# A delta-rule recurrence in chunks: another order of TensorE's groups, and of ScalarE's copies and loads

## The chip, the cores and the metric

The kernel runs on one core of a Trainium2 chip. The metric is the device time of one execution in microseconds. TensorE (PE), VectorE (DVE), ScalarE (ACT), GpSimd (POOL) and the DMA queues (issued here from SyncE, SP, and from ScalarE) run side by side and meet at semaphores. The text calls the groups of TensorE instructions by the functions that issue them.

## The reference

Three parts follow one another: a recurrence over 768 steps for 4 batches and 8 heads of width 40, then a mixture of 8 experts with the best two of each token, then a feed-forward layer. The change is in the first alone:

```python
for t in range(S):                       # S = 768, D = 40
    y[:, :, t] = einsum('bhd,bhde->bhe', rt, state)
    Sa = einsum('bhde,bhe->bhd', state, at)
    state = state * wt[:, :, None, :] - einsum('bhd,bhe->bhde', Sa, bt) \
            + einsum('bhd,bhe->bhde', vt, kt)
# x = y as rows (3072 x 320): experts (two of 8, 320 -> 1024 -> 320), then 320 -> 2048 -> 320
```

## The kernel before

`stage_a` computes the recurrence. The 768 steps are cut into 24 chunks of 32 (index k); four chunks make a super-chunk of 128 steps (index s), here called a round: rounds 0 to 5, and c = k mod 4 is the chunk's place in it (first to fourth). Within a chunk the 32 steps are solved at once: the effect of `a` and `b` on each other is a triangular matrix, whose inverse VectorE computes for a whole round ahead, and everything else is matrix products on TensorE for 32 pairs of batch and head.

One chunk on TensorE, in the order before (L703 to L779):
- `first` (L528): a times the state, into PSUM banks 4 and 5, on top of `lkv` (L537: k-gram times v), which was issued at the end of the chunk before; so was `gv` (L546), the gram of v and r, into bank 4
- `gram_of(0)` (L697): half of a later round's grams, `lk` (L568) or `lb` (L558), into banks 6 and 7
- `turn_S` (L595) transposes the state into banks 2 and 3; in a first chunk four products carry the state into banks 0 and 1 (L718); `grow_K` (L627) adds v times k to the state
- `solve` (L602) applies the inverse TT, into bank 7; `gram_of(1)`, into banks 4 and 5
- for the output y of the chunk before, k-1: `read_S` in two halves (L617), `add_B` (L646), `add_K` in two halves (L655), with `turn_P` (L612), `tok` (L578), `rows` (L587) and the two halves of `grow_B` (L636) in between
- `gp` (L665) into banks 6 and 7, then `lkv` and `gv` of the next chunk

The small groups `first`, `gv`, `read_S`, `add_K` and `grow_B` work on tiles of 32 or 40 rows and as many columns of the array; the profile shows each float32 product as two matmuls. `tok` is issued once in first and fourth chunks and twice in third ones (`TOKS`, L93); second chunks have `rows` four times instead, from round 1 on. Grams end with chunk 17.

ScalarE follows the same order (L463 to L514) with copies from PSUM: Xs, GvT, gram 0 (four copies), S0, PTs, gram 1, Pn, tok, rows, the new state S0T, then `chunk(k + 2)` (L432), which issues the six DMAs of the chunk after next, and last Gpb (L513), the copy of `gp`. GpSimd masks LkT, GvT and Gpb (L246 to L258), and multiplies decays into AT, BT and KT (L225 to L243). `add_B` needs the masked Gpb, and the next chunk's `gram_of(0)` waits for the copy Gpb to leave banks 6 and 7 (L711).

VectorE (L375 to L399) runs the inverse of round s+1 as single steps between the other work: 14 half steps in the first chunk of a round, 12, 18 and then all that are left (`steps`, L382). Ahead of each chunk's steps it writes y of the chunk two before (`y_out`, L349), which waits for the second half of `add_K`:

```python
dve.wait_ge(q["p_y"], k + 1)     # L351, in y_out(k); raised by add_K(k, 1), L663
```

So the many steps of a fourth chunk stand behind `y_out` of the round's second chunk, and `decay` (L342), which gives `first` of the next round its state, behind the last step. At i == 8 of a first chunk `suffix` waits for the load P, of a second one `prefix` for the load U. SP's queue (L198 to L218) writes the inverse to DRAM, reads it back in two layouts (Lt, TT), and then loads the next round (`wide`, L126: P, AT, BT, KT) and, behind `y_out`, its U (`decays`, L132).

The order on all engines is written out by hand; semaphore counts in the code hold it together. `before(k)` (L102) is the number of gram copies done before chunk k.

## Time and profile before

| | |
|---|---|
| three timed runs | 1625.28, 1632.70, 1630.61 us; median 1630.61 |
| profiled execution | 1626.74 us, span of its records 1625.0 us |
| TensorE | 1313.9 us busy (81%), granted clock 0.87 over the span |
| VectorE, ScalarE, GpSimd | 921.0 (57%), 653.4 (40%), 315.4 us (19%) |
| recurrence | first chunk from 94 us, last rows of y at 636 us |
| starts of rounds 0 to 5 | 94.0, 201.3, 291.3, 389.0, 477.9, 556.3 us |

The profile was taken in one execution, and times within it are microseconds from its start. The page gives sums over the span; the recurrence has to be looked at alone, by stretches. "PEclk" is the share of full speed that TensorE's clock was granted: 1.00 is 2.4 GHz, 0.50 is 1.2 GHz. In rows in order of time, neighbouring instructions of one line are merged (x16), and brackets hold the idle time ahead of them with the work that ended it; "issue" means that no wait is seen. Small groups of different lines overlap in such rows.

### The profile page before, as it was taken

The numbers are of one execution on the slowest core, as the hardware profiler recorded it, in microseconds if no ns is written. First come the engines' busy times: TensorE is split into PE (matmuls) and PEld (weight loads), VectorE is DVE, ScalarE is ACT, GpSimd is POOL, SyncE is SP. The second block draws the span as 40 slices with busy tenths as digits, with TensorE's granted clock in tenths as the row PEclk, the third lists the DMA queues.
The fourth block names the chain that finished last, engine by engine and source line by source line (L and its number), as shares of the span: only waits on it lengthen the run. The fifth ranks groups of instructions, "written<-read, shape, count | busy, mean of one in ns | idle before, by whom it ended". The sixth has DMA issues, their size and how long they took to land. (4 is left out here: it accounts for less than half of the span.)

```text
span 1625.0 us, 40719 instructions
## 1 busy us (share of the span) xinstructions
PE 1313.9 (81%) x16814; PEld 1194.8 (74%) x16814; DVE 921.0 (57%) x1547; ACT 653.4 (40%) x1451; POOL 315.4 (19%) x255
## 2 busy tenths in 40 slices
PE   0546869798789895005999999999993999999998
PEld 0435758586677684005999999999993889889887
DVE  4575939555683502505777877777772453544533
ACT  0422434334344232204666666766661333323332
POOL 1332425241332110660000000000003210110000
PEclk9985877758687876557999999999996999999999
DMA  8577272624532212736667677677662110110000
GB/s 182 116 245 167 57 154 55 156 66 94 136 76 57 57 49 87 245 121 212 217 222 253 212 231 246 210 241 237 207 207 61 45 37 13 50 41 8 16 17 17
DMA packets 168287, 208.01 MB, mean 128 GB/s; under 512 B 86984, under 2 KB 138312, under 8 KB 164656
## 3 DMA queue, kind: packets, MB, share of 16 engines
q1 hardware_dynamic: 126532, 153.16, 32.5%
q0 software_dynamic: 9088, 36.05, 6.6%
q10 hardware_dynamic: 32540, 16.92, 4.2%
q8 instruction: 103, 1.69, 0.4%
q14 instruction: 24, 0.20, 0.0%
HBM read 163.75 MB, written 42.34 MB: 127 GB/s over the span
## 5 line engine op out<-in xcount | busy, mean ns | idle before, releaser
L331 DVE TENSOR_TENSOR prod<-Tl,Lt 128x1 f32<-128x1 f32 (+30 forms) x186 | 150.0, 807 | 40.1 <-DMA Lt<-lscr 33.9
L1241 DVE TENSOR_TENSOR gf<-psM,low 128x512 f32<-128x512 f32 x96 | 66.4, 691 | 179.0 <-ACT low L1279 179.0
L1084 PE MATMUL psE<-w2h,hh 128*128 128x320 f32 x496 | 155.7, 314 | 0.0
L1279 ACT ACTIVATE low<-psM 128x512 f32<-128x512 f32 x96 | 57.5, 599 | 242.2 <-PE psM L1337 242.2
L1086 PE MATMUL psE<-w2h,hl 128*128 128x320 f32 x496 | 153.3, 309 | 0.0
L1085 PE MATMUL psE<-w2l,hh 128*128 128x320 f32 x496 | 153.2, 309 | 0.0
L1069 PE MATMUL psE<-xh,w1h 128*128 128x256 f32 x496 | 141.2, 285 | 5.6 <-DVE w1l L974 5.6
L1070 PE MATMUL psE<-xl,w1h 128*128 128x256 f32 x496 | 141.1, 284 | 0.0
L1071 PE MATMUL psE<-xh,w1l 128*128 128x256 f32 x496 | 141.0, 284 | 0.0
L974 DVE TENSOR_TENSOR w2l<-w2t,w2h 128x320 fp32r<-128x320 f32 x248 | 122.2, 493 | 11.9 <-ACT w2h L969 11.9
L1316 PE MATMUL psM<-woh,gh 128*128 128x320 f32 x384 | 119.9, 312 | 2.9 <-DVE gl L974 2.3
L1141 DVE SCALAR_TENSOR_TENSOR hl<-psE,hh 128x256 fp32r<-128x256 f32 x248 | 105.3, 424 | 26.9 <-ACT hh L1110 3.6
L1318 PE MATMUL psM<-woh,gl 128*128 128x320 f32 x384 | 118.7, 309 | 0.0
L1317 PE MATMUL psM<-wol,gh 128*128 128x320 f32 x384 | 118.5, 309 | 0.0
L1110 ACT ACTIVATE hh<-psE 128x256 fp32r<-128x256 f32 x248 | 95.3, 384 | 53.3 <-PE psE L1073 52.1
L1156 POOL DMA_DIRECT2D ysort<-ys x31 | 22.3, 719 | 480.4 <-DVE ys L1148 480.4
L969 ACT ACTIVATE w2h<-w2t 128x320 fp32r<-128x320 f32 x248 | 114.8, 463 | 0.5
L974 DVE TENSOR_TENSOR w1l<-w1t,w1h 128x1024 fp32r<-128x1024 f32 (+1 forms) x93 | 108.1, 1218 | 2.1
L258 POOL TENSOR_TENSOR Gpb<-Gpb,neg_m 128x1024 f32<-128x1024 f32 x24 | 59.4, 2476 | 225.2 <-ACT Gpb L406 225.2
L1069 PEld LDWEIGHTS psE<-xh,w1h 128*128 128x128 f32 x496 | 95.9, 193 | 6.0 <-issue 6.0
L1051 PE MATMUL psE<-ident,xs 128*128 128x128 f32 x186 | 26.0, 277 | 89.7 <-DMA w1t<-in_w_dram 89.7
L335 DVE TENSOR_REDUCE Tl<-prod 128x1 f32<-128x1 f32 (+30 forms) x186 | 93.6, 503 | 5.8
(171 smaller groups left out, 3319.8 us busy)
## 6 DMA issues: line engine op xcount, KB each, us to landing
w2t<-in_w_dram SPq DMA_DIRECT2D x31, 1280.0 KB, 6.2
w1t<-in_w_dram SPq DMA_DIRECT2D x31, 1024.0 KB, 8.2
w1t<-in_w_dram SPq DMA_DIRECT2D x62, 256.0 KB, 8.6
xsort<-xT POOLq DMA_DIRECT2D x1, 9920.0 KB, 35.9
xs<-xsort SPq DMA_DIRECT2D x31, 320.0 KB, 5.7
ysort<-ys POOLq DMA_DIRECT2D x31, 320.0 KB, 4.1
P<-in_wR_dram SPq DMA_DIRECT2D x6, 838.5 KB
U<-in_wE_dram SPq DMA_DIRECT2D x6, 838.5 KB
```

The costliest lines, as they stand in the source:

```text
L331: mark(nc.vector.tensor_tensor(prod[:, 0:t, 0:t], Tl[:, 0:t, CH - t:CH], Lt[:, t:t + 1, CH - t:CH].to_broadcast([128, t, t]), ALU.mult))
L969: return nc.scalar.activation(hi, src, ACT.Copy)
L974: return nc.vector.tensor_tensor(lo, src, hi.bitcast(F32), ALU.subtract)
L1069: mm(o, w1h[:, j, fs], xh[:, p, j, :], start=(j == 0), stop=False)
L1070: mm(o, w1h[:, j, fs], xl[:, p, j, :], start=False, stop=False)
L1071: mm(o, w1l[:, j, fs], xh[:, p, j, :], start=False, stop=False)
L1084: mm(o, hh[:, f, sl], w2h[:, f, :], start=(f == 0), stop=False)
L1085: mm(o, hh[:, f, sl], w2l[:, f, :], start=False, stop=False)
L1086: m = mm(o, hl[:, f, sl], w2h[:, f, :], start=False, stop=(f == NF - 1))
L1316: mm(o, gh[:, f % 4, sl], woh[:, f, :], start=(f == 0), stop=False)
L1317: mm(o, gh[:, f % 4, sl], wol[:, f, :], start=False, stop=False)
L1318: m = mm(o, gl[:, f % 4, sl], woh[:, f, :], start=False, stop=(f == NF - 1))
```

## The change

- TensorE: `gv` of a chunk moves from the end of the chunk before to its own chunk, behind `turn_P`. `add_B` comes between the halves of `read_S`; `gram_of(1)` moves from behind `solve` to behind the second half of `grow_B`, and uses banks 6 and 7 like `gram_of(0)`. The second half of `read_S` and the first of `add_K` follow it. `gp` now waits for the copies of gram 1, and the second half of `add_K` comes behind `gp`.
- ScalarE: the copies follow that order (GvT behind Pn, gram 1 behind S0T), and `chunk(k + 2)` is issued behind the copy Gpb. That copy waits for `add_B` of the chunk before (`o_y`) in place of `add_K` (`p_y`).
- `first` waits for `lkv` by a new semaphore, `o_X`. Before the loop the banks of the grams alternate as they did.

```diff
             def gram(dst, n, done):
                 act.wait_ge(q["p_G"], n + 1)
-                bank = 6 - 2 * (n % 2)
+                bank = 6 if n >= 12 else 6 - 2 * (n % 2)
...
                 copy(Xs[:, :, :, :].rearrange("p h b d -> p h (b d)"), ps[:, 4:6, 0:160], "a_X")
-                act.wait_ge(q["p_Gv"], k + 1)
+                gram_of(0)
+                act.wait_ge(q["p_Str"], k + 1)
                 if k >= 2:
                     act.wait_ge(q["p_y"], k - 1)
-                copy(GvT[:, k % 2, :, :, :].rearrange("p h b t -> p (h b t)"), ps[:, 4, 256:512], "a_gv")
-                gram_of(0)
-                act.wait_ge(q["p_Str"], k + 1)
                 copy(S0[:, k % 2, :, :].rearrange("p (i g) m -> p i (g m)", i=2), ps[0:EP, 2:4, 0:4 * EP], "a_S0")
                 act.wait_ge(q["p_PT"], k + 1)
                 if k:
                     act.wait_ge(q["p_Gp"], k)
                 copy(flat(PTs[:, :, :]), ps[0:EP, 7, :], "a_PT")
-                gram_of(1)
                 act.wait_ge(q["p_P"], k + 1)
                 if k:
                     act.wait_ge(q["p_S"], k)
                 for x in range(2):
                     copy(Pn[:, :, x, :], ps[:, 6, 0:4 * EP].rearrange("p (g m) -> p g m", g=4)[:, :, 64 * x:64 * x + D],
                          "a_Pn" if x else None, scale=-1.0)
+                act.wait_ge(q["p_Gv"], k + 1)
+                copy(GvT[:, k % 2, :, :, :].rearrange("p h b t -> p (h b t)"), ps[:, 4, 256:512], "a_gv")
                 if s + 1 < NS_ and TOKS[c]:
                     tok(s + 1, TOKS[c][0])
                 if c == 1 and s:
...
                     act.wait_ge(q["p_S"], k + 1)
                     copy(S0T[:, :, :, 0:D].rearrange("p (i h) b d -> p i (h b) d", i=2),
                          ps[0:EP, 0:2, 0:320].rearrange("p i (g d) -> p i g d", d=D), "a_S")
+                gram_of(1)
                 if s + 1 < NS_ and len(TOKS[c]) > 1:
                     tok(s + 1, TOKS[c][1])
                 if c == 1 and s:
                     rows(s - 1, 2)
                     rows(s - 1, 3)
+                act.wait_ge(q["p_Gp"], k + 1)
+                if k:
+                    act.wait_ge(q["o_y"], 4 * k - 2)
+                copy(Gpb[:, :, :, :].rearrange("p (i x) h m -> p x i (h m)", x=2),
+                     ps[:, 6:8, :].rearrange("p x (i m) -> p x i m", i=2), "a_Gp")
                 if k + 2 < NK:
                     chunk(k + 2)
-                act.wait_ge(q["p_Gp"], k + 1)
-                if k:
-                    act.wait_ge(q["p_y"], k)
-                copy(Gpb[:, :, :, :].rearrange("p (i x) h m -> p x i (h m)", x=2),
-                     ps[:, 6:8, :].rearrange("p x (i m) -> p x i m", i=2), "a_Gp")
...
                 for p in range(2):
                     for h in range(4):
-                        mm(ps[Z_[h], 4 + p, 0:NB * D], LkT[:, s % 2, c, p, h, :], Vd[:, k % 2, p, h, :],
-                           start=True, stop=False, skip_group_check=True)
+                        m = mm(ps[Z_[h], 4 + p, 0:NB * D], LkT[:, s % 2, c, p, h, :], Vd[:, k % 2, p, h, :],
+                               start=True, stop=False, skip_group_check=True)
+                m.then_inc(q["o_X"], 1)
...
             pe.wait_ge(q["a_G"], 12)
             lkv(0)
-            gv(0)
             for k in range(NK + 1):
...
                     if grams(k) and c < 2:
-                        lk(s + 1, 2 * c + i)
+                        lk(s + 1, 2 * c + i, 6)
                     elif grams(k):
-                        lb(s + 2, 2 * (c - 2) + i)
+                        lb(s + 2, 2 * (c - 2) + i, 6)
 
...
-                    pe.wait_ge(q["p_Gv"], k + 1)
+                    pe.wait_ge(q["o_X"], k + 1)
                     first(k)
...
                     pe.wait_ge(q["a_X"], k + 1)
                     pe.wait_ge(q["a_G"], before(k) + (1 if grams(k) else 0))
                     solve(k)
-                    pe.wait_ge(q["a_gv"], k + 1)
-                    gram_of(1)
                 if k:
                     if k < NK:
                         pe.wait_ge(q["a_S0"], k + 1)
                     else:
                         pe.wait_ge(q["v_y"], k - 1)
                     read_S(k - 1, 0)
-                    pe.wait_ge(q["o_y"], 4 * k - 3)
-                    read_S(k - 1, 1)
+                    pe.wait_ge(q["g_gp"], k)
+                    add_B(k - 1)
                 if k < NK:
                     pe.wait_ge(q["a_PT"], k + 1)
                     turn_P()
-                if k:
-                    pe.wait_ge(q["g_gp"], k)
-                    add_B(k - 1)
-                if k < NK:
+                    gv(k)
+                    pe.wait_ge(q["a_Pn"], k + 1)
+                    pe.wait_ge(q["o_S"], 2 * k + 1)
+                    grow_B(k, 0)
+                    pe.wait_ge(q["a_gv"], k + 1)
                     if s + 1 < NS_ and TOKS[c]:
-                        pe.wait_ge(q["a_G"], before(k + 1))
                         tok(s + 1, TOKS[c][0])
                     if c == 1 and s:
-                        pe.wait_ge(q["a_G"], before(k + 1))
                         pe.wait_ge(q["v_y"], 4 * s)
                         rows(s - 1, 0)
                         rows(s - 1, 1)
-                    pe.wait_ge(q["a_Pn"], k + 1)
-                    pe.wait_ge(q["o_S"], 2 * k + 1)
-                    grow_B(k, 0)
+                    pe.wait_ge(q["o_S"], 2 * k + 2)
+                    grow_B(k, 1)
+                    gram_of(1)
                 if k:
+                    pe.wait_ge(q["o_y"], 4 * k - 3)
+                    read_S(k - 1, 1)
                     pe.wait_ge(q["g_gv"], k)
                     pe.wait_ge(q["o_y"], 4 * k - 1)
                     add_K(k - 1, 0)
                 if k < NK:
-                    pe.wait_ge(q["o_S"], 2 * k + 2)
-                    grow_B(k, 1)
+                    if s + 1 < NS_ and len(TOKS[c]) > 1:
+                        pe.wait_ge(q["a_tok"], 4 * (s + 1) + TOKS[c][0] + 1)
+                        tok(s + 1, TOKS[c][1])
+                    if c == 1 and s:
+                        pe.wait_ge(q["a_row"], 4 * (s - 1) + 2)
+                        rows(s - 1, 2)
+                        rows(s - 1, 3)
+                    pe.wait_ge(q["a_G"], before(k + 1))
+                    gp(k)
                 if k:
                     pe.wait_ge(q["o_y"], 4 * k)
                     add_K(k - 1, 1)
-                if k == NK:
-                    break
-                if s + 1 < NS_ and len(TOKS[c]) > 1:
-                    pe.wait_ge(q["a_tok"], 4 * (s + 1) + TOKS[c][0] + 1)
-                    tok(s + 1, TOKS[c][1])
-                if c == 1 and s:
-                    pe.wait_ge(q["a_row"], 4 * (s - 1) + 2)
-                    rows(s - 1, 2)
-                    rows(s - 1, 3)
-                gp(k)
                 if k + 1 < NK:
-                    pe.wait_ge(q["a_G"], before(k + 1))
                     if s + 1 < NS_ and TOKS[c]:
                         pe.wait_ge(q["a_tok"], 4 * (s + 1) + TOKS[c][-1] + 1)
                     if c == 1 and s:
                         pe.wait_ge(q["a_row"], 4 * s)
                     lkv(k + 1)
-                    gv(k + 1)
```

## Rows read from the trace of the kernel before

**Rows 1.** First line of the page.
```profile
span 1625.0 us, 40719 instructions
```

**Rows 2.** Table by stretch: us; busy us and instructions of each engine; clock; DMA.
```profile
201.30:291.30 90.00, 71.99 (x1860) 60.10 (x1860) 59.50 (x83) 34.78 (x92) 31.14 (x20) 0.79 0.46 109
291.30:389.00 97.70, 82.77 (x1860) 69.29 (x1861) 57.21 (x83) 34.37 (x91) 31.83 (x20) 0.70 0.42 101
389.00:477.80 88.80, 74.12 (x1860) 61.17 (x1860) 59.65 (x82) 34.46 (x91) 30.79 (x20) 0.77 0.47 103
...
144.00:636.00 492.00, 418.19 (x10555) 348.74 (x10544) 273.82 (x391) 177.68 (x461) 152.59 (x97) 0.76 0.37 86
```

**Rows 3.** VectorE in order of time: start us, us, instruction, [idle before, releaser].
```profile
180.28 0.69 DVE L357 TENSOR_TENSOR xT<-psA,U 104x512 f32<-104x512 f32 x1
...
269.92 0.68 DVE L357 TENSOR_TENSOR xT<-psA,U 104x512 f32<-104x512 f32 x1
...
290.48 0.81 DVE L344 TENSOR_TENSOR S0T<-psA,Wend 104x640 f32<-104x640 f32 x1
...
365.45 0.69 DVE L357 TENSOR_TENSOR xT<-psA,U 104x512 f32<-104x512 f32 x1 [6.11 <-PE psA L661]
...
456.88 0.69 DVE L357 TENSOR_TENSOR xT<-psA,U 104x512 f32<-104x512 f32 x1 [0.33 <-PE psA L661]
```

**Rows 4.** TensorE in order of time, chunks 5, 6 to 7, and 9.
```profile
233.55 2.08 PE L574 MATMUL psA<-AT,KT 40*128 40x128 f32 x15 [5.57 <-issue]
...
269.16 0.51 PE L661 MATMUL psA<-GvT,Kk 32*40 32x32 f32 x31
269.60 0.58 PE L582 MATMUL psA<-ident,BT 104*128 104x104 f32 x4
...
270.46 1.16 PE L668 MATMUL psA<-RT,PTs 40*128 40x128 f32 x16
271.56 0.75 PE L543 MATMUL psA<-Vd,LkT 128*32 128x160 f32 x16
272.24 0.76 PE L554 MATMUL psA<-RT,VT 40*32 40x32 f32 x64
273.28 0.77 PE L533 MATMUL psA<-S0T,AT 40*32 40x40 f32 x64 [0.28 <-PE psA L554]
275.86 1.44 PE L564 MATMUL psA<-BT,AT 40*128 40x128 f32 x16 [1.81 <-ACT Gpb L406]
...
321.49 1.65 PE L599 MATMUL psA<-ident,S0T 104*128 104x104 f32 x8 [0.72 <-DVE xT L357]
...
326.73 1.93 PE L609 MATMUL psA<-TT,Xs 128*40 128x128 f32 x16 [1.30 <-issue]
```

**Rows 5.** ScalarE and its DMA queue in order of time, end of chunk 14.
```profile
457.83 0.32 ACTq L438 DMA_DIRECT2D RT<-in_rE_dram  x1
...
461.28 1.02 ACT L406 ACTIVATE Gpb<-psA 128x1024 f32<-128x1024 f32 x1 [2.65 <-issue]
...
464.12 1.54 ACT L406 ACTIVATE LbS<-psA 32x256 f32<-32x256 f32 x4 [1.21 <-PE psA L564]
```

**Rows 6.** Waits of TensorE, 144 to 636 us: total, times, longest.
```profile
PE psA L533 <- issue: 15.8, 8, 5.1
...
PE psA L564 <- ACT Gpb L406: 5.9, 6, 1.8
...
PE psA L574 <- ACT Gpb L406: 4.4, 3, 2.0
...
PE psA L599 <- ACT Gpb L406: 2.4, 4, 1.0
```

**Rows 7.** Table by stretch, as rows 2, of short stretches.
```profile
249.20:262.80 13.60, 13.13 (x216) 10.93 (x216) 13.26 (x14) 5.09 (x14) 13.42 (x8) 0.50 0.27 71
...
276.50:280.00 3.50, 3.50 (x28) 2.75 (x26) 3.43 (x3) 2.37 (x5) 3.05 (x2) 0.51 0.01 3
321.50:358.20 36.70, 34.41 (x514) 29.66 (x516) 23.46 (x38) 11.29 (x32) 16.51 (x10) 0.50 0.34 83
```

More of the change, by code:

```diff
@@ L88, in stage_a @@
                  "z_v z_g e_A e_B e_K v_P v_U v_end v_dve v_inv v_y v_S "
-                 "o_S o_y p_X p_Gv p_G p_Str p_P p_tok p_rows p_PT p_S p_y p_Gp "
+                 "o_S o_X o_y p_X p_Gv p_G p_Str p_P p_tok p_rows p_PT p_S p_y p_Gp "
                  "a_X a_gv a_G a_S0 a_Pn a_tok a_row a_PT a_S a_Gp g_lk g_gv g_gp").split()
@@ L556, in gv, with lb @@
                 m.then_inc(q["p_Gv"], 1)
-            def lb(s, c):
-                bank = 6 - 2 * (c % 2)
+            def lb(s, c, bank):
                 pe.wait_ge(q["e_A"], 2 * s + c // 2 + 1)
@@ L566, in lb, with lk @@
                 m.then_inc(q["p_G"], 1)
-            def lk(s, c):
-                bank = 6 - 2 * (c % 2)
+            def lk(s, c, bank):
                 pe.wait_ge(q["e_A"], 2 * s + c // 2 + 1)
@@ L676, in _ @@
                     pe.wait_ge(q["a_G"], c - 1)
-                lb(0, c)
+                lb(0, c, 6 - 2 * (c % 2))
             for c in range(4):
                 pe.wait_ge(q["a_G"], 4 + c - 1)
-                lk(0, c)
+                lk(0, c, 6 - 2 * (c % 2))
             pe.wait_ge(q["a_G"], 8)
@@ L689, in _ @@
                     pe.wait_ge(q["a_G"], 8 + c - 1)
-                lb(1, c)
+                lb(1, c, 6 - 2 * (c % 2))
             pe.wait_ge(q["a_G"], 12)
             lkv(0)
-            gv(0)
             for k in range(NK + 1):
```

## The prediction

> **What bounds the kernel now.** I read the page first, then a table by stretch, the waits, and at last the order of time on VectorE, TensorE and ScalarE. The change touches only the recurrence, which is about 540 of the 1625.0 us; everything after 636 us keeps its instructions [rows 1, 2]. In the loop TensorE is busy 418 of 492 us at 0.76 of its clock [rows 2], so it looks like the bound. It is so only in part. The loop takes 90.0, 97.7 and 88.8 us for three of its rounds of four chunks, though their TensorE work is the same x1860 [rows 2].
>
> What paces a round is VectorE's inverse. In round 1 the decay that stands behind it starts at 290.48 us and takes 0.81, and first() of chunk 8 waits for it; I call its end, 291.3, the handover. Working back, VectorE spends the 19.9 us before the decay on the inverse without idling, from the end of y_out(5), 269.92 + 0.68 [rows 3]. y_out(5) needs the last add_K of chunk 5, which in the kernel before ends in chunk 6 at 269.16 + 0.51 = 269.67 [rows 4]. In round 3 the same y_out waited 0.33 us for it, in round 0 it came without a wait, in round 2 it waited 6.11 us [rows 3]. So three rules set a round:
> - from handover to turn_S of the second chunk: VectorE and DMAs (tscr, Lt, 16 TT issues, P, suffix, y_out), about 30 us: from the handover at 291.3 to 321.49, where turn_S of chunk 9 has waited 0.72 us for y_out [rows 4];
> - from there to the last add_K of that chunk, in the third: TensorE, 235.6 (end of the gram at 233.55) to 269.67 = 34.1 us in round 1, 321.49 to 365.4 = 43.9 in round 2, where y_out waited for it. VectorE got to y_out(5) at 269.92, so TensorE's slack there was 0.25 us [rows 3, 4];
> - from there to the handover: 21.0 us of VectorE, against 18 to 19 that TensorE would need. The last chunk of a round has 2 to 3 us to spare.
>
> Only the middle stretch, and rounds 4 and 5 where no P and U are loaded, answer to TensorE.
>
> **The change part by part.** Durations are of one execution, whose own time is 1626.74 us for a span of 1625.0.
>
> *Chunk loads behind the copy of Gp.* Six DMAs hold ScalarE from 457.83 to 461.2 in chunk 14, 3.4 us, and Gpb's copy stands behind them: it starts at 461.28, though gp() takes only some 1.1 us of that time [rows 4, 5]. TensorE waits for that copy 5.9 + 4.4 + 2.4 = 12.7 us in 13 places [rows 6]. In the new order the copy (1.02 us) starts when gp() ends, while TensorE has add_K, lkv and first() (0.35 + 0.7 + 0.9) to do: the wait goes. What is late next is what now stands behind the loads on ScalarE: Xs (the copy between those at 461.28 and 464.12, some 0.4) and gram 0 (1.54). After gp() they end at 1.1 + 3.5 + 0.4 + 1.5 = 6.6 to 7.0 us; at full clock TensorE reaches solve() after 0.35 + 0.7 + 0.2 + 0.7 + 1.1 + 0.9 + 1.2 = 5.1 us, so it stalls up to 1.9 there (0.8 where the S0 products stand between); at half clock it needs nearly twice as long and stalls nothing. The loads themselves are wanted a chunk later, at 14 us or more: nothing on the path, bounded by 0 and, if they land late as P does, by one stall like those below.
>
> *Value gram in its own chunk.* gv (0.76 at full clock, [rows 4]) leaves the place before first() and runs behind turn_P. It takes the same time; it covers the copies of Pn, so grow_B does not wait; GvT's copy, about as long as Xs's, then keeps the next group waiting some 0.2. first() still waits for the product before it, now lkv, 0.2 as before.
>
> *Gram 1 late and in banks 6 and 7.* gp() now waits for ScalarE's four copies of gram 1 (1.54 us like those at 464.12, behind the copy of S0T). After gram 1 TensorE has read_S 1 and add_K 0 (two quarters of small groups, 0.75) and in the third chunk tok (269.60 to 270.46, 0.86): the copy lands some 2.2 after gram 1, so gp() waits 0.6 in a third chunk and 1.5 in a fourth, first or the very first second one. With rows() in between (second chunks from round 1 on), none.
>
> *add_K(k-1, 1) behind gp(k).* This is the edit that reaches the path, since y_out waits for it. In the middle stretch of a round the last add_K now stands behind a second value gram (+0.76), the second tok (+0.86), gp() (+1.1) and its wait (+0.6), 3.3 in all [rows 4]; against that go the wait for Gpb (0.3 to 0.8 in third chunks; the longest of rows 6 is 2.0) and the drain between the halves of read_S (0.2). Sum +2.4 to +2.8 us for the stretch at the same clock.
>
> *The clock.* The granted clock is 0.51, the 1.2 GHz level, over the 3.5 us after 276.5, behind a 1.81 us wait for Gpb; at that level a gram took 2.08 us (233.55), and gp(), as many products of the same width, 1.16 at the higher one [rows 4, 7]. The other drop is in second chunks with rows(): rows, four small groups, rows, and then half the clock from 249.2 to 262.8 [rows 7]. The new order still puts gv, grow_B, rows and grow_B together, a little sooner, so gram 1 and the second rows may run at half: each of these then takes nearly twice its time, gram 1 and gp() 0.9 us more each. The old stretch already had half of that. I take +1.5 (bounds -1 to +2.4).
> The Trainium skill (TensorE: Matmul & The Clock Gate, "Why this matters for your kernels") asks for no idle gaps between bursts of matmuls because the clock falls after them. Here the trace agrees with its 1.81 us case. By that rule alone each of the 13 waits removed would give back its low stretch, some 2 us, 26 us in all; by the rows above most of those stand where VectorE paces, and the stalls at solve() and gp() may take their place.
>
> *Stalls called "issue".* Inside groups of equal small products TensorE stands still, 5.57 us after one product of the gram before 233.55, and first() lost 15.8 us so in all [rows 4, 6]. The change has the same instructions, with shorter runs of small ones. I take -1 us on the path (bounds 0 and -8, half of first()'s).
> The Trainium skill (Runtime: NRT & Kernel Launch, "Instruction fetch mechanics") says that fetching is hidden by the pace of issue; the 5.57 us inside one group speak against that, if fetching is their cause, which no row shows. By the page this term is 0.
>
> **The sum, by rounds.** What counts is how far the middle stretch ends behind VectorE's own arrival.
> - Round 0: VectorE goes on with y_out(1) at 180.28 without a wait; I take TensorE as just in time. Second chunk without rows: +2.4.
> - Round 1: TensorE 269.67 + 2.6 + 1.5 = 273.8 against 269.92: +3.9; if the stalls before turn_S of chunk 5 shrink, near 0. I take +3.
> - Round 2: chunk 9 ran wholly at half clock (321.5 to 358.2: 0.50, [rows 7]) after a stall of 1.30 us just ahead of solve() [rows 4]. A new order need not have it there: stretch 38 to 39.5 instead of 43.8, and the last chunk without its 2.3 us stall: -6 (bounds -9 and +3).
> - Round 3: y_out waited 0.33 us already, so the whole +2.4 shows, less the longer Gpb wait that goes: +2.
> - Round 4: middle stretch +4 (no grams, so no wait at gp()), first chunk without its Gpb wait, the longest (2.0): +2.
> - Round 5 and the end: of the three waits of turn_S for Gpb (2.4 us) some 2 go, about 1.3 at solve() come in two chunks, the end hangs as before on gp, Gpb, mask_gp, add_B: 0.
> - Spread of small groups: -1 on the path.
>
> Together +2.4 + 3 - 6 + 2 + 2 + 0 - 1 = +2.4; with gram 1's wait at gp() in the first chunk of round 4 (1.5 us, not hidden) about +4. Against 1626.74 that is 1630.7. The three runs have a median of 1630.61, 3.9 above the profiled one, and a new kernel will be timed as they were: 1634.
>
> **Rivals.**
> - *Faster: the clock stays up.* If the removed 12.7 us of waits and the split runs of small products keep TensorE at full clock, rounds 2, 4 and 5 gain (9, 6 and 5 us), round 3 and the start 0, since VectorE paces them. -18 with no cost elsewhere: 1613. For it: [rows 6, 7]. Against: the stretches of 30 and 21 us do not move.
> - *Slower: y_out released late in every round.* The middle stretch ends 5 us later in all five rounds (+2.6 from the order, +2.4 from an earlier fall of the clock in second chunks), and round 2's half-clock chunk comes back in some form. 5 x 5 = +25: 1656. It decides from the point where TensorE's last add_K ends more than the 0.25 us behind VectorE's arrival that round 1 has now. For it: 0.25 us of slack in round 1, 0.33 us of wait in round 3 [rows 3, 4]; against: TensorE's slack if its stalls before turn_S shrink.
> - *Slower: ScalarE sets the chunk.* Stalls of 1.9 us at solve() and 1.5 at gp() at full clock, each a place where the clock can fall. In the third chunks of five rounds and the six chunks of rounds 4 and 5 without rows: 11 x 1.2 = +13: 1644.
> - That the wait for Gpb does not go: only if another copy is late on ScalarE; then the first term is 0 and the result +6, within my forecast.
>
> **How the numbers follow.** Forecast 0.45, the faster rival 0.22, the two slower ones 0.20 and 0.13. A measurement of this kernel can tell about 0.5%, 8 us, from no change; the forecast's own range, 1622 to 1643, lies within that but for its edge, and so: faster 0.22, same 0.45, slower 0.33. The range for 8 in 10 goes to the two far rivals without their ends: 1614 to 1655.
>
> **What would show it.** After the change: no TensorE wait for Gpb's copy; ScalarE's DMA issues behind it; short idle of TensorE before solve() that names Xs or the gram copies, and before gp() one that names gram 1's copy; VectorE's y_out of a round's second chunk waiting for add_K in rounds 0, 1 and 3 by 2 to 5 us, with about 21 us from it to the next first(); rounds 1 to 3 at 88 to 95 us. I am wrong if rounds 1 and 3 are shorter than 87 us, if y_out does not wait, or if the granted clock over 144 to 636 us leaves 0.72 to 0.82.

## The result, and the profile after

The changed kernel takes 1656.86 us, median of 4 runs (1652.37 to 1659.39), against 1629.39 (1625.28 to 1632.70): a ratio of 1.0181, 95% interval [1.0137, 1.0225]. It is slower by 27 us, past the upper end of the range, 1655. The profiled execution took 1659.39 us. First two lines of the page, its span and TensorE's granted clock in 40 slices:

```profile
span 1657.7 us, 40697 instructions
...
PEclk9975777678587766555999999999997899999999
```

Table by stretch of the changed kernel: us; busy us and instructions of TensorE, its weight loads, VectorE, ScalarE, GpSimd; clock; DMA share; GB/s. The rows are rounds 1 to 5, the whole loop from 140 us to the last `rows`, and the two later stages:

```profile
206.30:297.50 91.20, 78.69 (x1860) 64.83 (x1860) 59.62 (x83) 34.74 (x91) 31.55 (x21) 0.72 0.46 107
297.50:392.60 95.10, 79.33 (x1862) 65.65 (x1863) 54.55 (x83) 34.87 (x91) 30.48 (x20) 0.75 0.42 101
392.60:492.70 100.10, 81.42 (x1860) 67.35 (x1860) 53.67 (x83) 34.86 (x91) 30.07 (x20) 0.70 0.42 96
492.70:576.40 83.70, 73.22 (x1796) 60.32 (x1796) 43.22 (x70) 28.76 (x75) 15.15 (x12) 0.72 0.25 58
576.40:665.30 88.90, 80.36 (x1876) 67.63 (x1876) 4.03 (x6) 21.14 (x52) 12.30 (x8) 0.65 0.16 41
140.00:665.30 525.30, 449.68 (x10640) 371.94 (x10640) 269.35 (x392) 180.42 (x463) 150.55 (x98) 0.71 0.34 82
665.30:1657.70 992.40, 843.36 (x5655) 802.02 (x5654) 571.08 (x1050) 445.34 (x907) 124.22 (x130) 0.92 0.44 141
```

The same stretch, from 140 us to the last `rows`, in the kernel before:

```profile
140.00:635.90 495.90, 422.18 (x10640) 351.87 (x10640) 275.44 (x392) 178.52 (x461) 152.59 (x97) 0.76 0.37 87
```

This pair of rows is the main reading. The loop is 29.4 us longer, and the same 10640 products keep TensorE busy 27.5 us longer. The time in which it is not busy is nearly unchanged, 75.6 against 73.7 us. So the waits did not grow in sum; they moved, and the products ran slower, at a granted clock of 0.71 instead of 0.76. (A clock of 0.71 over 525.3 us is 0.29 x 525.3 x 2 = 305 us at the lower level; before it was 238. I call this the low time. Summed from the clock's own records, without the rounding, it is 300 and 237; the later figures from rows carry the same error of some 5 us.) The later stages took 992.4 against 989.1 us with the same busy time. The lower clock is not one execution's luck: over the whole kernel it was 0.853 to 0.859 in the four timed runs, and 0.861 to 0.882 in the 87 of the kernel before that were timed beside the experiments.

Against the starts of rounds in the kernel before, round 1 starts 5.0 us later; rounds 1 to 5 then take +1.2, -2.6, +11.3, +5.2 and +9.3 us, together the 29.4.

Waits of TensorE in the changed kernel over the loop (line, releaser, us in total, times, longest):

```profile
PE psA L533 <- DVE S0T L344: 23.9, 5, 6.8
...
PE psA L533 <- issue: 7.7, 2, 4.5
...
PE psA L667 <- ACT LkT L406: 2.1, 2, 1.6
PE psA L667 <- ACT LbS L406: 2.0, 4, 0.6
```

The waits for Gpb (12.7 us, [rows 6]) are gone and `first`'s issue stalls fell from 15.8 to 7.7, all as forecast. In their place `first` (L533) waits 23.9 us for `decay`, once in each of the five handovers. Before, it waited there for 1.4 us in all, since TensorE mostly came late itself. VectorE in order of time (start us, us, instruction, [idle before <- releaser]) shows why:

```profile
185.42 0.69 DVE L357 TENSOR_TENSOR xT<-psA,U 104x512 f32<-104x512 f32 x1 [1.74 <-PE psA L660]
...
292.88 2.68 DVE L331 TENSOR_TENSOR prod<-Tl,Lt 128x961 f32<-128x961 f32 x1
295.60 1.16 DVE L335 TENSOR_REDUCE Tl<-prod 128x31 f32<-128x961 f32 x1
296.67 0.81 DVE L344 TENSOR_TENSOR S0T<-psA,Wend 104x640 f32<-104x640 f32 x1
...
369.82 0.69 DVE L357 TENSOR_TENSOR xT<-psA,U 104x512 f32<-104x512 f32 x1 [6.18 <-PE psA L660]
...
470.18 0.69 DVE L357 TENSOR_TENSOR xT<-psA,U 104x512 f32<-104x512 f32 x1 [4.97 <-PE psA L660]
...
553.40 0.69 DVE L357 TENSOR_TENSOR xT<-psA,U 104x512 f32<-104x512 f32 x1 [3.68 <-PE psA L660]
```

`y_out` of each round's second chunk now waits for `add_K` (1.74, 0.52, 6.18, 4.97, 3.68 us), and 20.0 to 22.2 us later comes `decay`. That stretch was 19.6 to 20.6 us before. Its last product, 128x961, takes 2.68 us here, and 1.16 in the kernel before, where the decay of [rows 3] stands behind it:

```profile
288.21 1.16 DVE L331 TENSOR_TENSOR prod<-Tl,Lt 128x961 f32<-128x961 f32 x1
```

The mask of Gpb on GpSimd, which before began at 292.09, behind the decay, now runs beside it. GpSimd in order of time, in the changed kernel:

```profile
292.21 2.34 POOL L258 TENSOR_TENSOR Gpb<-Gpb,neg_m 128x1024 f32<-128x1024 f32 x1 [6.13 <-ACT Gpb L406]
```

The same happens to the last product in rounds 2 and 3 (2.81 us each), and in round 4 to an earlier one.

### The profile page after: what moved, and what is told of

It reads as the page before. It is cut to its first block and busy times, and to the rows that moved or that the text cites. A ratio compares the mean times of both kernels' runs of the same rounds, so it can differ in the third digit from the quotient of the medians.

```text
span 1657.7 us, 40697 instructions
## 1 busy us (share of the span) xinstructions
PE 1340.0 (81%) x16814; PEld 1214.1 (73%) x16814; DVE 914.6 (55%) x1547; ACT 655.0 (40%) x1451; POOL 313.0 (19%) x255
## 5 line engine op out<-in xcount | busy, mean ns | idle before, releaser
L331 DVE TENSOR_TENSOR prod<-Tl,Lt 128x1 f32<-128x1 f32 (+30 forms) x186 | 145.6, 783 | 36.9 <-DMA Lt<-lscr 30.7
L1148 POOL DMA_DIRECT2D ysort<-ys x31 | 22.2, 717 | 482.9 <-DVE ys L1140 482.9
L357 DVE TENSOR_TENSOR xT<-psA,U 104x512 f32<-104x512 f32 x24 | 16.5, 688 | 148.0 <-PE psA L660 148.0
```

Of the source, the lines that this page charges most:

```text
L331: mark(nc.vector.tensor_tensor(prod[:, 0:t, 0:t], Tl[:, 0:t, CH - t:CH], Lt[:, t:t + 1, CH - t:CH].to_broadcast([128, t, t]), ALU.mult))
```

## The experiments

Every ratio is to the kernel before, run on the same chip, with its 95% interval. "Low" is the low time of the loop, and "busy" TensorE's, both from the row from 140 us to the last `rows` of the profiled execution. (Before: 0.76, loop 495.9, busy 422.2, low 238. After: 0.71, 525.3, 449.7, 305.) Each profile is one execution, which can lie at either edge of its kernel's timed runs; the ratios are of all of them. A difference of two ratios is called clear only where it is larger than their intervals together allow.

**e1: the last add_K back.** The changed kernel, with

```diff
                     add_K(k - 1, 0)
+                    pe.wait_ge(q["o_y"], 4 * k)
+                    add_K(k - 1, 1)
 ...
                     gp(k)
-                if k:
-                    pe.wait_ge(q["o_y"], 4 * k)
-                    add_K(k - 1, 1)
```

> The changed kernel with one group back: the second half of add_K(k-1) stands right behind the first half again, ahead of the second tok or the rows, gram 1's wait and gp(). All else is as changed. Theory A (y_out is released late, and the inverse of the fourth chunk with it): in the changed kernel first() of a round's first chunk waited 23.9 us for the decay in 5 places. The group moves 2.5 to 3 us forward in third chunks, so y_out of a round's second chunk waits that much less, and the time falls by 2.5 to 3 us in each of five rounds, 12 to 15 us, to about 1643. Theory B (the lower clock of TensorE, 0.72 instead of 0.76, and ScalarE's stalls are the cost): the group only changes place, so under 4 us, 1653 to 1657. Theory C (the chunk loads behind Gpb's copy): likewise no change.

**e2: the same, and `chunk(k + 2)` on ScalarE back ahead of Gpb's wait and copy.**

> As the kernel before in this list, and the chunk loads of ScalarE ahead of Gpb's copy again; gv in its own chunk, gram 1 late and the split read_S stay as changed. Theory C (ScalarE's loads ahead of Xs and gram 0 stall solve(), and the earlier mask of Gpb on GpSimd slows VectorE's last inverse steps, 2.8 us instead of 1.16 for one of them): 6 to 10 us faster than with the loads last, 1633 to 1640. Theory A: no difference between the two but the waits for Gpb that come back in places where VectorE paces, within 4 us. Theory B: slower by some 8 us, since the waits of first chunks for Gpb (up to 2 us each) come back and the clock falls after each.

**e3: add_K alone.** In the kernel before, `add_K(k - 1, 1)` moves behind `gp(k)`; ScalarE waits for `gp`'s banks on `o_y` instead of `p_y`.

> The kernel before with one group moved: the second half of add_K(k-1) behind gp(k), ahead of lkv. ScalarE's waits that named its semaphore now name the first half (the data they protect is free by then), so ScalarE is not held by it. Theory A: y_out of a round's second chunk comes 2 to 2.5 us later in rounds 0, 1, 3 and 4, where it had 0 to 0.33 us of slack, and y_out(0) likewise: +8 to +12 us, about 1640. Theories B and C: within 3 us of before.

**e4: the loads alone.** In the kernel before, on ScalarE:

```diff
-                if k + 2 < NK:
-                    chunk(k + 2)
                 act.wait_ge(q["p_Gp"], k + 1)
 ...
                      ps[:, 6:8, :].rearrange("p x (i m) -> p x i m", i=2), "a_Gp")
+                if k + 2 < NK:
+                    chunk(k + 2)
```

> The kernel before with the six chunk loads issued behind Gpb's copy, nothing else. Theory C: slower by 4 to 10 us, from stalls of solve() behind Xs and gram 0 and from the mask of Gpb that now runs beside VectorE's last inverse steps. Theory A: the middle stretches get 0.3 to 0.8 us shorter each, VectorE paces the rest: within 3 us of before. Theory B: TensorE's 12.7 us of waits for Gpb go and the granted clock rises from 0.76 to 0.80 or more: 10 to 20 us faster.

Measured: e1 1.0102 [1.0059, 1.0146], e2 1.0290 [1.0240, 1.0339], e3 0.9963 [0.9933, 0.9994], e4 0.9965 [0.9930, 1.0001]. The late add_K costs 0.8% (13 us) in the changed order, as theory A had it, and nothing in the old one, where theory A missed. Loads behind Gpb cost nothing in the old order, against theory C, and save 1.9% in the new one: e2 is 30 us slower than e1, which no theory had (the nearest said 8). So neither is a fixed price, and 1% of the loss is in what e1 still has: the late gram, the value gram's place, the small groups' order.

Nor is a wait for `decay` a loss by itself. In e3 and e1, over the loop:

```profile
PE psA L533 <- DVE S0T L344: 12.2, 4, 4.5
```

```profile
PE psA L533 <- DVE S0T L344: 12.3, 4, 5.8
```

In e3 `y_out` of each round's second chunk waits for `add_K` too, for 1.1 to 4.4 us, and the kernel is no slower than before, with the same wait at `first` as in e1. (e3 also frees ScalarE's copies earlier; that part was not tried alone.)

**e7: the value gram back.** e1, with `gv(k + 1)` again behind `lkv(k + 1)`, and GvT's copy again behind Xs's.

> The changed kernel with two things back: the second half of add_K early (as in the first experiment, 1.010 of before), and gv of the next chunk at the chunk's end, with GvT's copy behind Xs. What is left of the change is gram 1 late in banks 6 and 7 with gp() waiting for its copy, add_B between the halves of read_S, and the loads last. Theory D (the second value gram in the stretch from turn_S of a second chunk to the last add_K of a third is what is left of the loss: +0.7 us in each of five middle stretches and the same in rounds 4 and 5): 4 to 6 us faster than with gv in its chunk. Theory E (gram 1 late: gp(), the masks and the chunk's end wait for ScalarE's copies, and TensorE's clock falls sooner): no difference, within 3 us of 1.010 of before.

**e8: more of VectorE's steps ahead of the late y_out.** The changed kernel with `steps = {0: 14, 1: 12, 2: 24, 3: 64}`.

> The changed kernel, TensorE's and ScalarE's order untouched; VectorE alone runs 24 half steps of the inverse between y_out of a round's first and second chunk instead of 18, so 6 fewer (some 4 us) stand behind the y_out that waits for the late add_K. Theory A (that wait and the handover behind it cost the 24 us at first()): rounds 0 to 4 get 1.7, 0.5, 4, 4 and 3.7 us shorter, less what turn_S of the fourth chunk may wait for y_out: 8 to 13 us faster than the changed kernel, 1.008 to 1.013 of before. If the late add_K costs by TensorE's order itself (its clock, drains): no change.

**e9 and e10: steps moved into the first chunk**, in the kernel before with loads last (e9) and in the changed one (e10):

```diff
-            steps = {0: 14, 1: 12, 2: 18, 3: 64}
+            steps = {0: 30, 1: 14, 2: 10, 3: 64}
 ...
-                    if i == 8 and s + 2 < NS_:
-                        if c == 0:
+                    if s + 2 < NS_:
+                        if c == 0 and i == 28:
                             suffix(s + 2)
-                        if c == 1:
+                        if c == 1 and i == 13:
                             prefix(s + 2)
```

> The kernel before with the loads last (0.9965 of before) and the inverse's steps dealt out anew on VectorE: 30 half steps in the first chunk with suffix at the 29th instead of the 9th, 14 in the second with prefix at the 14th, 10 in the third, 8 in the fourth. The steps fill VectorE's idle time ahead of P (12.9 us a round) and U (8 us). Theory A's base, that VectorE paces a round from handover to handover: decay comes some 10 us after the last y_out instead of 20, TensorE never waits at first(), rounds 0 to 3 get 2 to 5 us shorter each until TensorE paces them: 8 to 20 us faster, 0.984 to 0.992 of before. If TensorE paces the rounds: no change.

> The changed kernel with the same new dealing of VectorE's steps and nothing else. Theory A: no wait of first() for the decay is left (23.9 us in 5 places before), and the place of add_K no longer matters: 15 to 24 us faster than the changed kernel, 1.003 to 1.009 of before. Theory B (TensorE's own order and clock are the larger part of the loss): less than 8 us faster, and the distance to the kernel before with the same steps stays above 20 us.

Measured: e7 1.0150 [1.0098, 1.0203], e8 1.0123 [1.0074, 1.0171], e9 0.9912 [0.9873, 0.9951], e10 1.0063 [1.0028, 1.0099]. The value gram is not the cost here: without it e7 should have been 4 to 6 us faster than e1 by theory D, and is not faster. e8 and e10 give back 0.6 and 1.2% with VectorE's tail shortened, as they should if the tail paces the handovers (e8's part lies within the noise); but e10 stays 1.5% above e9, which has the same steps. This part is not VectorE's. The waits of `first` for `decay` go in e9 and e10, and fall to 2.4 us in e8. Some come back elsewhere: in e8 `turn_S` waits 12.6 us for `y_out`, and in e10 `solve` for the load of the inverse TT:

```profile
PE psA L608 <- DMA TT<-tscr: 10.5, 3, 4.2
```

**e11: gram 1 late**, on top of e4: `gram_of(1)` behind `add_K(k - 1, 1)` in banks 6 and 7, its copies behind S0T's, and

```diff
+                    pe.wait_ge(q["a_G"], before(k + 1))
                     gp(k)
```

> The kernel before with its chunk loads behind Gpb's copy (as in the run of that edit alone, 0.9965 of before), and one edit of the change on top: the second gram of a chunk stands behind add_K(k-1, 1), in banks 6 and 7, its copy behind S0T's, and gp(k) waits for that copy; the value gram, the halves of read_S and the pairing grow_B/add_K stay as before. Of the about 25 to 30 us (1.5 to 1.85%) by which the changed order is still slower once the late add_K is undone, each theory places the larger part. Theory E, the late gram: gp() waits 0.6 us at full clock for the gram's copy in chunks without rows, the clock falls there, and third chunks start slower: ratio 1.008 to 1.015 of before, low-clock time over the loop at 240 us or more against 214. Theory F, the small groups set apart: this run stays at the loads-last run, 0.993 to 1.001, since nothing here unpairs a group.

**e12: the small groups apart**, on top of e4: read_S 0, turn_P, add_B, grow_B 0, tok and rows 0 and 1, grow_B 1, read_S 1, add_K 0, add_K 1, tok and rows 2 and 3, gp.

> The kernel before with its chunk loads behind Gpb's copy, and the order of the small groups as in the change: read_S 0, turn_P, add_B, grow_B 0, tok and rows 0, 1, grow_B 1, read_S 1, add_K 0, add_K 1, tok and rows 2, 3, gp; both grams early and the value gram at the chunk's end as before. Theory F (each small group alone costs a drain of 0.18 us before its successor and 0.44 against 0.33 us itself, some 0.6 us per chunk; and a row of small groups without a wide product between lets the clock fall in second chunks): ratio 1.006 to 1.015. Theory E (the late gram is the cost): 0.993 to 1.001, as the loads-last run.

**e13**: e9 with e11's late gram, the value gram in its own chunk and grow_B 0 behind it.

> The best kernel so far (loads last, and the filler of the noise stage moved: 0.991 of before) with two edits of the change on top: gram 1 late, and the value gram in its own chunk with grow_B 0 behind it. Theory E (late gram costs): 1.004 to 1.010 of before. Theory F (small groups apart cost, here they are not): 0.986 to 0.994, a version as fast as or faster than the best.

**e14**: e1 with gram 1 back behind `solve(k)`, in banks 4 and 5. The value gram, which now waits for gram 1's copy, is then summed on top of what gram 1 left in bank 4: the output is wrong, the instructions are the same, and only the time counts.

> The same question from the other side: the changed kernel with add_K(k-1, 1) back behind add_K(k-1, 0) (1.0102 of before in its own run), and gram 1 back to its early place, behind solve(k) with its copy behind PTs, so gp() waits for no gram. Left of the change: the value gram in its own chunk, the small groups apart, loads last. Theory E: 0.994 to 1.002 of before. Theory F: 1.007 to 1.014, as with the late gram.

Measured: e11 1.0012 [0.9985, 1.0039], e12 1.0164 [1.0104, 1.0224], e13 1.0147 [1.0069, 1.0225], e14 1.0144 [1.0096, 1.0193]. From e4, the late gram costs 0.5%, at the edge of the noise, and the small groups 2.0%: theory F by e11 and e12. e13 speaks against both as they stood, since it keeps most groups interleaved and is slow. The same rows of e4, e11 and e12:

```profile
140.00:623.40 483.40, 411.04 (x10638) 342.08 (x10636) 279.89 (x392) 178.45 (x461) 148.56 (x97) 0.78 0.37 89
```

```profile
140.00:644.70 504.70, 432.77 (x10640) 360.21 (x10640) 267.82 (x392) 179.36 (x464) 150.41 (x98) 0.73 0.36 85
```

```profile
140.00:656.70 516.70, 444.94 (x10656) 368.55 (x10648) 276.33 (x392) 178.81 (x465) 147.49 (x97) 0.74 0.35 84
```

From e4 to e12 the loop grows by 33.3 us and busy time by 33.9, from e4 to e11 by 21.3 and 21.7 (e11's profiled execution was one of its slowest). Part of e12's is direct. TensorE in order of time in chunk 14 of e4, at full clock:

```profile
443.03 1.10 PE L623 MATMUL psA<-RT,S 40*40 40x32 f32 x64
...
446.44 0.51 PE L642 MATMUL psA<-Pn,Bk 32*40 32x40 f32 x32
446.77 0.47 PE L661 MATMUL psA<-GvT,Kk 32*40 32x32 f32 x30
...
447.82 0.58 PE L582 MATMUL psA<-ident,BT 104*128 104x104 f32 x4
...
448.68 1.16 PE L668 MATMUL psA<-RT,PTs 40*128 40x128 f32 x16
```

and of e12:

```profile
456.46 0.51 PE L623 MATMUL psA<-RT,S 40*40 40x32 f32 x32
...
458.75 0.51 PE L642 MATMUL psA<-Pn,Bk 32*40 32x40 f32 x32 [0.27 <-ACT Pn L406]
...
460.06 0.51 PE L642 MATMUL psA<-Pn,Bk 32*40 32x40 f32 x32
460.50 0.51 PE L623 MATMUL psA<-RT,S 40*40 40x32 f32 x32
461.19 1.09 PE L661 MATMUL psA<-GvT,Kk 32*40 32x32 f32 x64 [0.18 <-PE psA L623]
462.21 0.58 PE L582 MATMUL psA<-ident,BT 104*128 104x104 f32 x4
...
463.07 1.16 PE L668 MATMUL psA<-RT,PTs 40*128 40x128 f32 x16
```

Interleaved, the four quarters take 447.82 - 446.44 = 1.38 us; apart, 0.44 + 0.44 and 1.02. With the waits of 0.27 and 0.18, from the first read_S to gp is 5.65 us in e4 and 6.61 in e12: 0.96 us a chunk, 22 us over 23 chunks at most. Not all of that reaches the loop's length: e4's `first` waits 10.3 us for `decay`, e12's only 1.3, so some 9 us of it fell into time in which TensorE had waited. The low time is 213 us in e4 and 269 in e12; if work at the lower level takes twice its time, 56 us more of it cost at most 28 of the 33.3 us (an estimate), and the two parts overlap. And e14 against e1 says that in the changed order the early gram gains nothing (1.0144 against 1.0102).

**e15, e16, e17: the parts of e12, each alone on top of e4.** e15 moves read_S 1 to just ahead of grow_B 0; e16 exchanges add_K 0 and grow_B 1; e17 moves grow_B 0 ahead of tok and rows. **e19** is e11 with the value gram in its own chunk, the small groups interleaved as before.

> The kernel before with its chunk loads last (0.9965 of before), and read_S's second half moved from behind the first to behind tok and rows 0, 1, ahead of grow_B 0; grow_B and add_K stay interleaved. Theory F1 (the undone interleaving is the cost): 0.993 to 1.001, since a half alone takes 0.44 us and the pair 1.04. Theory F2 (any half of a small group set apart costs the clock): 1.005 to 1.015.

> The kernel before with its chunk loads last, and grow_B 0, grow_B 1, add_K 0, add_K 1 in this order instead of grow_B 0, add_K 0, grow_B 1, add_K 1. By the trace of the run with all the small groups apart, add_K's halves behind one another take 0.51 each and the pairs 1.39 for all four: Theory F1: +0.5 to 0.7 us a chunk on the path and its share of the clock, 1.004 to 1.012 of before. Theory F3 (grow_B 0 ahead of tok and rows is the cost, with its wait for Pn's copy and a further drain): this run stays at 0.993 to 1.001.

> The kernel before with its chunk loads last, and grow_B 0 ahead of tok and rows 0, 1, where it waits for Pn's copy (0.27 us in the run with all the small groups apart); add_K 0, grow_B 1, add_K 1 stay behind them. Theory F3: 1.004 to 1.012 of before, with the clock of second chunks falling sooner, since turn_P, add_B and grow_B then stand ahead of the rows. Theory F1: 0.995 to 1.003.

> The kernel before with its chunk loads last and the late gram (1.0012 of before in its own run), and the value gram in its own chunk behind turn_P with its copy behind Pn's; the small groups stay interleaved. If the value gram's place is free, as its removal from the changed order says (1.0102 with it in its own chunk, 1.015 without): 0.997 to 1.005. If it is what made the combined version slow (1.0147): 1.010 to 1.018; the difference would then be the small products that it puts together with add_B's and grow_B's surroundings.

Measured: e15 1.0067 [1.0035, 1.0100], e16 1.0055 [1.0017, 1.0093], e17 0.9997 [0.9965, 1.0030], e19 1.0228 [1.0148, 1.0308]. Against e4 the three parts cost 1.0, 0.9 and 0.3%, in sum 2.2%, as e12 has it (2.0%): read_S's half apart costs as F2 has it, the undone interleaving as F1 has it, and grow_B's place (F3) almost nothing. e19 was a miss: the value gram's place is not free, and costs more than either expectation had. Four kernels, all with the loads last, the late gram and the early add_K, form a table (small differences aside: in e1 and e7 gram 1 stands ahead of the second read_S, and Gpb's copy waits for less):

| | small groups interleaved | apart |
|---|---|---|
| value gram at the chunk's end | e11 1.0012 | e7 1.0150 |
| in its own chunk | e19 1.0228 | e1 1.0102 |

With the value gram at the chunk's end, taking the groups apart costs 1.4%; with it in its own chunk, as in the change, taking them apart saves 1.3%. The value gram's move costs 2.2% where the groups are interleaved; where they are apart, the 0.5% that it saves is within the noise. So neither edit is the cost of the changed kernel by itself: both together cost 0.9%, the value gram's move alone clearly more, the groups apart alone no less. The row of e19's loop, and two places in chunk 10:

```profile
140.00:673.90 533.90, 455.26 (x10656) 376.60 (x10656) 265.96 (x392) 182.72 (x465) 147.97 (x98) 0.70 0.35 81
```

```profile
375.89 0.57 PE L581 MATMUL psA<-ident,BT 104*128 104x104 f32 x4 [0.48 <-ACT GvT L406]
...
380.98 1.87 PE L667 MATMUL psA<-RT,PTs 40*128 40x128 f32 x16 [0.83 <-ACT LbS L406]
382.77 1.29 PE L543 MATMUL psA<-Vd,LkT 128*32 128x160 f32 x16
384.25 0.93 PE L533 MATMUL psA<-S0T,AT 40*32 40x40 f32 x64 [0.18 <-PE psA L543]
```

tok waits for GvT's copy (with the groups behind it, 11.0 us in 23 places of the loop), gp for the gram's, and within gp the clock falls: gp takes 1.87 instead of 1.16, lkv 1.29 instead of 0.75. That this made e13 slow too is likely, since it has the value gram in the same place, but not shown. In e11 gp waited for the gram's copy as well:

```profile
PE psA L666 <- ACT LbS L406: 10.4, 8, 1.7
PE psA L666 <- ACT LkT L406: 8.2, 5, 1.6
```

18.6 us in 13 places, yet its low time is 273 us against 320 in e19: why the value gram behind add_B makes the clock fall so much more often was not settled.

**e18 and e9 again: the late add_K in the fastest kernel.**

> The fastest kernel so far (loads last and the noise filler moved, 0.9912 of before) with the last add_K behind gp(k), as in the change. In that kernel y_out of a round's second chunk waits for add_K already (1.0 to 7.7 us in five rounds), so TensorE sets it: if the theory of a late y_out holds, the move shows in full, +1.1 us in four to five rounds, 0.994 to 0.998 of before. If, as in the kernel before, what it releases earlier (the copies and grow_B behind it) pays for it: 0.988 to 0.993.

> The same kernel as in its first run (0.9912 [0.9873, 0.9951] of before), for a comparison on one chip: 0.988 to 0.995.

Measured: e18 0.9871 [0.9827, 0.9916], e9 0.9913 [0.9882, 0.9944]. The late add_K is free in the old order here too, though y_out waits for it; its expectation by the late y_out was a miss. Both beat the kernel before; between them the measurement does not decide. The row of e9, from its first run:

```profile
140.00:612.60 472.60, 412.49 (x10646) 345.16 (x10640) 258.00 (x372) 179.07 (x461) 153.34 (x97) 0.77 0.39 92
```

Busy time is 9.7 us below before's, and time not busy 13.6 below, in one of its fastest executions: this is VectorE's shorter tail together with the loads, and some luck with the clock.

**All profiled executions together.** Over the 20 of this study, a straight line through the loop's length against the low time read from the records has a slope of 0.52 us per us, with a correlation of 0.95. Half a microsecond per microsecond is what work costs that takes twice its time at the lower level, as a gram does (2.08 against 1.16 us, [rows 4]). TensorE's gaps (60 to 79 us) correlate with the length at 0.54 only. If half of the low time is taken off the loop, an estimate of its length at full clock, before and after come to 378 and 375 us, e4 and e12 to 377 and 381. All 20 lie between 364 and 388, so a difference of a few microseconds decides nothing, but the 29.4 us of the changed kernel are not there. So the clock carries most of its loss, perhaps all; which sequences make it fall is known only edit by edit.

## Why the prediction was wrong

- *The clock, +1.5 us (bounds -1 to +2.4).* This is the step that failed. The same products took 27.5 us longer (rows from 140 us), with some 65 us more of low time. I priced one fall in second chunks, and put it into round 1 alone. Low time rose in first, second and fourth chunks, by 21, 18 and 21 us, and stayed as it was in third ones; round 5, put at 0, ran at 0.65 and took 88.9 us against 79.6, the largest surprise beside round 3 (100.1 against 88.8, put at +2). I had read the clock as following the waits, so that removing them could only help; the waits stayed the same in sum and the clock still fell.
- *No term for groups taken apart, nor for how it goes together with the value gram.* "With shorter runs of small ones" stood there as a gain of 1 us. e12 puts the regrouping at 2.0% in the old order, with 0.96 us a chunk as its direct part; the quarters of 0.35 us that I carried over hold only while grow_B and add_K interleave (apart they take 0.44 to 0.51). In the changed order the same regrouping gains 1.3% (e1 against e19), so it can't be named as the cost there. Which of the edits lowers the clock in the changed kernel stays open: its late add_K accounts for 0.8 of the 1.8%, and for the other 1.0% no single edit was found.
- *add_K behind gp, +2.4 to +2.8 in the middle stretch.* The mechanism was right: y_out waits in every round, between 0.52 and 6.18 us (I had said 2 to 5 in rounds 0, 1 and 3), and `first` waits for `decay` 23.9 us in all. Undoing it gives 0.8%, 13 us; the terms of rounds 0, 1 and 3 were 7.4. But e3 and e18 show the same edit free in the old order, so its price was not one of the edit. Part of what e1 gives back is clock: its profiled low time is 247 us, 53 below the changed kernel's.
- *VectorE's 21 us from y_out to the handover* were taken as fixed. From the start of y_out to the start of `decay` they were 19.6 to 20.6 and are 20.0 in round 0 and 21.5 to 22.2 after it, since Gpb's mask slows one of the last steps.
- *Round 2, -6*: 95.1 against 97.7, -2.6.
- *The wait for Gpb goes*: right. *Up to 1.9 at solve*: right. `solve` stands still for 0.5 to 1.8 us in five chunks, 6.2 us in all; in four of them the profile says "issue", but each ends 0.1 us behind ScalarE's fourth gram copy. *0.6 and 1.5 at gp*: right in size (up to 0.6 in third chunks, and 1.6 once), but in 6 places only, 4.1 us in all. *Issue stalls -1*: those of `first` fell by 8.1, but what is saved ahead of a handover is waited out there.
- *What would show it.* y_out's waits were to be 2 to 5 us in rounds 0, 1 and 3, and are 1.74, 0.52 and 4.97; rounds 1 to 3 at 88 to 95, and they are 91.2, 95.1 and 100.1. The clock over 144 to 636 us, 0.72, lies on the lower edge of what I allowed. Of my three signs of being wrong none came: they asked whether rounds are too short, and not whether rounds 3 and 5 are too long.
- *Slips in the working*, none of which decides: ScalarE's 1.1 + 3.5 + 0.4 + 1.5 are 6.5 us, not 6.6 to 7.0; from the end of add_K at 269.67 to the handover at 291.3 are 21.6, not 21.0; the faster rival's gains of 9, 6 and 5 are 20, not 18.
- *The rivals.* "y_out released late in every round" has the right number, 1656, in part by luck: its place and its handover waits are there, and e1 gives back 13 of its 25 us, but it has the loss as 5 us in each of rounds 0 to 4, and the rounds took +5.0, +1.2, -2.6, +11.3, +5.2 and, in round 5, +9.3. "The clock stays up" was wrong in sign; the rule behind it, no gaps between bursts, is not enough here, since the clock fell with the gaps unchanged. I had given that rival more weight than the opposite case, a clock that falls more often though the waits go, which had no rival of its own.

## What to carry to other kernels

Compare the busy time of the same instructions before and after, by stretch: where it grows and idle time doesn't, the loss is the clock or lost overlap between groups, and no wait in the profile will name it. The loop's length less half its low time tells the two apart roughly. Price an edit of a hand-written order only in the order in which it will stand: here a move cost 0.8% in one and nothing in the other, and taking the small groups apart cost 1.4% with the value gram in one place and saved 1.3% with it in the other. Two edits that are each tried alone against the same base do not say what both do. Where one engine paces a handover, move its work ahead of its last wait: that gave 0.5% in the old order (e9, twice, against e4) and 1.2% in the new one (e10).

## What the runs showed of the hardware

Two groups of small products on different tiles, interleaved, ran in 1.38 us against 1.90 one after the other (e4, e12). GpSimd's mask of 128x1024 ran from 292.21 to 294.55; VectorE's product of 128x961, begun at 292.88, took 1.52 us longer than alone, nearly the 1.67 us that the mask still had to run. In round 0 VectorE's came first, and the mask was the one that took longer, 3.30 us, while the product kept its 1.16:

```profile
203.15 1.16 DVE L331 TENSOR_TENSOR prod<-Tl,Lt 128x961 f32<-128x961 f32 x1
```

```profile
203.22 3.30 POOL L258 TENSOR_TENSOR Gpb<-Gpb,neg_m 128x1024 f32<-128x1024 f32 x1 [6.64 <-ACT Gpb L406]
```

The Trainium skill (SBUF — State Buffer, "SBUF: two separate sides") says that a VectorE instruction with two SBUF inputs and a GpSimd instruction that reads SBUF shut each other out until the first is done; by that rule, the trace agrees. The stalls that the profile calls "issue" came to 47 us of TensorE's time over the loop before and 32 after (5.3 of them the waits at `solve` for ScalarE's copies), 50 in e4, 32 in e11, 22 in e19, 24 in e1 and 58 in e15. They change with the order of the groups, for a reason that no run here shows.
